# The last output shares regrouped by sign, the last store cut in two, and the table of the first products issued by ScalarE

### What does this kernel compute?

```python
def _attn_ref(x):
    X = np.fft.fft(x, axis=1)
    X = np.fft.fft(X, axis=2)
    return X.real.astype(np.float32)

def _moe_ref(x, w_in, w_out, alpha):          # (6016, 256), (256, 2048), (2048, 256), (2048,)
    h = x @ w_in
    g = np.maximum(h, 0.0) + alpha * np.minimum(h, 0.0)
    return (g @ w_out).astype(np.float32)

def _moe2_ref(x, w_in, w_out):
    h = x @ w_in
    g = h * (1.0 / (1.0 + np.exp(-h)))
    return (g @ w_out).astype(np.float32)
```

### What was edited?

Three things are changed. SyncE no longer loads the table dm; ScalarE issues both halves, after its first activation. Each piece of G takes both kinds q of one row half r before the other row half. And at the end the four last shares are taken sign by sign (0 and 2 for sign 1, then 1 and 3 for sign 0); sign 1 is copied and stored as before, while ScalarE copies both banks of sign 0, and each of them is stored by itself as soon as it is copied.

```diff
@@ SyncE
-            def load_dm(r):
-                sp.dma_start(dm[:, r], dmat[:, r]).then_inc(dm_in[r], 16)
-
-            load_dm(0)
             load_w(0)
-            load_dm(1)
             load_x(0)
             load_w(1)
...
             for c in range(NC):
                 if c + 2 < NC:
                     load_x3(c + 2)
-                store_y(2, c)
-            for s in range(2):
-                sp.wait_ge(y_stored[s], 16 * 2 * NC)
+                if c < NC - 1:
+                    store_y(2, c)
+            n = 2 * y_count(2, NC - 1)
+            sp.wait_ge(y_act, n + 1)
+            sp.wait_ge(y_dve, n + 1)
+            sp.dma_start(out[NC - 1, 1].rearrange("(t p) n -> p t n", p=P), y[:, 1]).then_inc(y_stored[1], 16)
+
+            sp.wait_ge(y_act, n + 2)
+            sp.dma_start(out[NC - 1, 0, 0:P, :], y[:, 0, 0, :]).then_inc(y_stored[0], 16)
+            sp.wait_ge(y_act, n + 3)
+            sp.dma_start(out[NC - 1, 0, P:, :], y[:, 0, 1, :]).then_inc(y_stored[0], 16)
+            sp.wait_ge(y_stored[0], 16 * (2 * NC + 1))
+            sp.wait_ge(y_stored[1], 16 * 2 * NC)
@@ TensorE
             def G_product(n):
-                for q in range(2):
-                    for r in range(KT):
-                        if n == 0 and q == 0:
-                            pe.wait_ge(dm_in[r], 16)
-                        if q == 0:
-                            pe.wait_ge(w_in[n][r], 16)
+                for r in range(KT):
+                    if n == 0:
+                        pe.wait_ge(dm_in[r], 16)
+                    pe.wait_ge(w_in[n][r], 16)
+                    for q in range(2):
                         last = nc.tensor.matmul(PS[:, 2 * n + q, :], dm[:, r, q, :], w_raw[:, n, r, :],
                                                 start=(r == 0), stop=(r == KT - 1))
-                    last.then_inc(G_done, 1)
+                        if r == KT - 1:
+                            last.then_inc(G_done, 1)
...
-            def share(c, p, n, first, final):
+            def share(c, p, n, first, final, half=None):
...
+                    if half is not None and t == 0:
+                        last.then_inc(half, 1)
                 last.then_inc(y2_done, 1)
...
             share(NC - 1, NPAIR - 1, 0, True, False)
+            share(NC - 1, NPAIR - 1, 2, False, True)
             share(NC - 1, NPAIR - 1, 1, True, False)
-            share(NC - 1, NPAIR - 1, 2, False, True)
-            share(NC - 1, NPAIR - 1, 3, False, True)
+            share(NC - 1, NPAIR - 1, 3, False, True, half_done)
@@ ScalarE
             nc.scalar.activation(cos_part[:, 0:1], not_mid[:, :], ACT.Copy)
+            for r in range(KT):
+                nc.scalar.dma_start(dm[:, r], dmat[:, r]).then_inc(dm_in[r], 16)
             G_evacuate(0)
...
-            evacuate(2, NC - 1)
+            done, n = 4 * NPAIR * NC, y_count(2, NC - 1)
+            act.wait_ge(y2_done, done - 2)
+            act.wait_ge(y_stored[1], 16 * n)
+            nc.scalar.activation(y[:, 1, 0, :], PS[:, 2, 0:CW], ACT.Copy).then_inc(y_act, 1)
+            act.wait_ge(half_done, 1)
+            act.wait_ge(y_stored[0], 16 * n)
+            nc.scalar.activation(y[:, 0, 0, :], PS[:, 0, 0:CW], ACT.Copy).then_inc(y_act, 1)
+            act.wait_ge(y2_done, done)
+            nc.scalar.activation(y[:, 0, 1, :], PS[:, 1, 0:CW], ACT.Copy).then_inc(y_act, 1)
@@ VectorE
-            evacuate(2, NC - 1)
+            done, n = 4 * NPAIR * NC, y_count(2, NC - 1)
+            dve.wait_ge(y2_done, done - 2)
+            dve.wait_ge(y_stored[1], 16 * n)
+            nc.vector.tensor_copy(y[:, 1, 1, :], PS[:, 3, 0:CW]).then_inc(y_dve, 1)
```

More of the change, by code:

```diff
@@ L234, in build @@
         silu_done, hi2_done, lo2_done = sem("silu_done"), sem("hi2_done"), sem("lo2_done")
-        y2_done, y_act, y_dve = sem("y2_done"), sem("y_act"), sem("y_dve")
+        y2_done, half_done, y_act, y_dve = sem("y2_done"), sem("half_done"), sem("y_act"), sem("y_dve")
         def halves(c, f, s):
```

### Where does the old version spend its time?

How to read it: one execution, slowest core, us unless ns; L and a number is a source line. 1 busy time by engine, 2 the same in 40 slices (tenths; PEclk the granted TensorE clock), 3 DMA queues, 4 the chain that set the end, 5 groups by cost and what they waited for, 6 DMA issues and landing times.

```text
span 943.7 us, 11662 instructions
## 1 busy us (share of the span) xinstructions
PE 936.9 (99%) x4030; PEld 758.0 (80%) x4030; DVE 559.2 (59%) x861; ACT 584.9 (62%) x1003; POOL 627.7 (67%) x569
## 2 busy tenths in 40 slices
PE   9999999999999999999999999999999999999997
PEld 4687888887788888888888888888888888888886
DVE  6899999886598888896433433344334333433332
ACT  4676766766476676675675565555555556555453
POOL 0398989888298898687678557556655655665443
PEclk9999999999999999999999999999999999999999
DMA  9411100100400100200300200110020011001001
GB/s 345 158 34 46 44 1 1 45 26 8 113 24 12 56 23 12 99 1 1 122 11 1 88 1 1 44 44 1 1 88 1 0 45 45 1 1 45 0 1 44
DMA packets 22949, 38.47 MB, mean 41 GB/s; under 512 B 4312, under 2 KB 18152, under 8 KB 22122
## 3 DMA queue, kind: packets, MB, share of 16 engines
q1 hardware_dynamic: 22890, 37.73, 11.8%
HBM read 25.36 MB, written 12.35 MB: 40 GB/s over the span
## 4 chain that ended last, share of the span: by engine, by line
PE 91%; DVE 0%; POOL 0%; issue 0%
PE PS L532 30%; PE PS L533 30%; PE PS L534 30%; PE PS L513 2%; POOL g_lo L1389 0%; DVE eo L1024 0%; DVE y L1082 0%
## 5 line engine op out<-in xcount | busy, mean ns | idle before, releaser
L1399 POOL TENSOR_TENSOR g_lo<-h,g_hi 128x502 fp32r<-128x502 f32 x192 | 247.5, 1290 | 196.1 <-ACT g_hi L914 192.8
L532 PE MATMUL PS<-g_lo,wo_hi 128*128 128x502 f32 x768 | 299.6, 390 | 0.3 <-POOL g_lo L1389 0.2
L533 PE MATMUL PS<-g_hi,wo_lo 128*128 128x502 f32 x768 | 298.9, 389 | 0.0
L534 PE MATMUL PS<-g_hi,wo_hi 128*128 128x502 f32 x768 | 297.7, 388 | 0.0
L1389 POOL TENSOR_TENSOR g_lo<-h,g_hi 128x502 fp32r<-128x502 f32 x192 | 243.8, 1293 | 76.2 <-ACT g_hi L881 67.1
L876 ACT ACTIVATE PS<-h,slope 128x502 f32<-128x502 f32 x192 | 123.5, 675 | 78.2 <-DVE h L1128 78.2
L532 PEld LDWEIGHTS PS<-g_lo,wo_hi 128*128 128x128 f32 x768 | 144.4, 188 | 32.1 <-issue 1.0
L534 PEld LDWEIGHTS PS<-g_hi,wo_hi 128*128 128x128 f32 x768 | 144.6, 188 | 30.5
L533 PEld LDWEIGHTS PS<-g_hi,wo_lo 128*128 128x128 f32 x768 | 144.3, 188 | 29.2
L900 ACT ACTIVATE h<-h 128x502 f32<-128x502 f32 x144 | 89.2, 619 | 108.5 <-DVE h L1160 104.6
L914 ACT ACTIVATE g_hi<-h 128x502 fp32r<-128x502 f32 x192 | 119.9, 625 | 53.9 <-PE PS L534 44.6
(11 more groups left out here) (140 smaller groups left out, 1153.2 us busy)
## 6 DMA issues: line engine op xcount, KB each, us to landing
xin<-xfold_dram SPq DMA_DIRECT2D x6, 1032.0 KB, 6.6
x_scratch<-y SPq DMA_DIRECT2D x12, 502.0 KB, 2.7
out_dram<-y SPq DMA_DIRECT2D x12, 502.0 KB, 3.7
stage<-w_out_dram SPq DMA_DIRECT2D x16, 256.0 KB, 2.9
trig_sb<-trig_dram SPq DMA_DIRECT2D x3, 754.0 KB, 13.1
w_raw<-w_in_dram SPq DMA_DIRECT2D x8, 256.0 KB, 6.4
x_even_raw<-x_scratch SPq DMA_DIRECT2D x3, 502.0 KB, 3.5
x_even_raw<-x_scratch SPq DMA_DIRECT2D x6, 251.0 KB, 3.9
```

Of the source, the lines that this page charges most:

```text
L532: nc.tensor.matmul(dst, a_hi, b_lo, start=first, stop=False, skip_group_check=more)
L533: nc.tensor.matmul(dst, a_lo, b_hi, start=False, stop=False, skip_group_check=more)
L534: last = nc.tensor.matmul(dst, a_hi, b_hi, start=False, stop=final, skip_group_check=more)
L1399: nc.gpsimd.tensor_tensor(g_lo[:, i, s, :], h[:, i, s, :], g_hi[:, i, s, :].bitcast(F32), ALU.subtract).then_inc(lo2_done, 1)
```

### How fast was the old version?

| what | value |
| --- | --- |
| time, median of 3 runs (range) | 945.57 us (944.85 to 946.6) |
| the profiled execution, its own time | 945.48 us |
| its span in the profile | 943.7 us |
| PE busy | 936.9 us (99%), 4030 matmuls |
| PEld busy | 758.0 us (80%) |
| DVE, ACT, POOL busy | 559.2, 584.9, 627.7 us (59%, 62%, 67%) |
| granted TensorE clock over the span | 0.999 |
| chain that ended last | PE 91% |

### What did the forecast say?

The prediction took TensorE to bound the kernel almost everywhere (936.9 of 943.7 us). It summed -0.9 us at the end and +0.3 at the start to -0.6, and forecast 944.9 us, range 943.7 to 946.2.

### Faster or slower?

The kernel needs nearly the same time, 0.22% more.

The kernel after takes 947.76 us (median of 15 runs, 946.83 to 948.82) against 946.03 (15 runs, 944.85 to 946.81): ratio 1.0022, 95% interval 1.0016 to 1.0029. The medians differ by 1.7 us; the ratio, which is worked out from all runs, makes it 2.1. That is slower, clear of the noise. The profiled execution took 947.82 us, with a span of 946.0, against 945.48 and 943.7.

The account below looks back on a forecast made before the run.

Parts of the forecast that it names:

- a queue of its own serves the table in 2.2 to 3.8 us: At the start, the table's first half alone in ScalarE's queue lands between 4.5 and 6.1, costing 0 to 1.2 us, likeliest 0.3.
- The issue time: At the start, ScalarE issues the table's first half after its activation (2.03 + 0.20), at about 2.25 us.
- The second half stalls nobody: At the start, the table's second half is wanted two passes later than before, so nothing waits for it; no cost.
- The weights and x, issued up to 0.9 us earlier, don't bind TensorE: At the start, SyncE's loads of weights and x go out up to 0.9 us earlier and don't hold TensorE up.
- The end, -0.9 us: After the last matmul, a smaller last store (251 KB) saves 0.8 us and ScalarE's copy alone some 0.09: -0.9 in sum.
- All idle time lies at the two ends, so the change can act only there: Whole kernel: TensorE is busy 936.9 of 943.7 us and idles only at start and end, where alone time can change.
- The way to slower: At the start, table at 6.1, full clock four passes later: +1.2 + 1.7 - 0.9, or 947.6 us; chance of slower 0.04.

### Why was the prediction wrong?

**What the measured time is due to.** The kernel became slower because the table of the first products, now issued by ScalarE at 1.62 us, landed at 9.17, and TensorE, with nothing else to do, stood still for 4.08 us. Moving only this issue into the kernel before gave 949.73 us, 4.1 more than the kernel before beside it; taking only it back from the kernel after gave 945.38, 2.4 less than the 947.76. The second figure is smaller; in the traces the new order of the products spares 1.4 us of the loss when the table is late, which fits. What made the landing late is the first load of x in SyncE's queue, issued at 1.65: with the same bytes issued at the same moment, but moved in pieces of 2064 bytes instead of 8256, the table landed at 5.36, and the kernel took 944.26 us.

**The step that failed: a queue of its own serves the table in 2.2 to 3.8 us.** The prediction took the two times that the table's halves had needed in SyncE's queue, the longer one behind two weight transfers, as bounds for a queue with nothing else in it, and got a landing between 4.5 and 6.1 and a cost of 0 to 1.2 us, likeliest 0.3. It took 7.55. The other queue isn't empty, and the core's 16 DMA engines serve both; from 7.0 to 9.0, while TensorE waited, they were full at 375 to 397 GB/s. In SyncE's queue the table's halves stood ahead of x by program order. In ScalarE's queue they stand beside it. The Trainium skill, DMA: Bandwidth & Descriptors, Queues, rings and completion order, says that each DMA engine "round-robins between the queue rows it has work for, at *packet* granularity", and that a packet is typically some 9 to 17 descriptors, so a turn there is more than one piece. The runs agree in that the length of the neighbour's pieces, and not its bytes alone, set the landing (9.17 against 5.36); how many pieces make a turn they don't show.

**The issue time was mis-sized the other way.** The prediction let ScalarE issue the table after its activation, at 2.25. The issue took place at 1.62, before the activation at 2.03, while ScalarE was still loading its table of functions (0.74 to 2.02). Being 0.6 us earlier than forecast didn't save it. With the issue ahead of everything, at 0.74, the table landed at 5.28 and TensorE waited for 0.18 us; that kernel took 944.39.

**The second half stalls nobody: right in the kernel after.** It landed at about 10.4, and with both kinds of one half taken first TensorE didn't need it before its fifth weight load, at 11.90. With the old order and the late table TensorE waited once more, ran at the low clock for longer, and stood 1.4 us later at the end of the first products. It isn't so in general: with x in short pieces the first half came at 5.36, and the second held the weight loads up until 7.49.

**The weights and x, issued up to 0.9 us earlier, don't bind TensorE: right here, because TensorE was late itself.** Issued 0.95 us earlier, x landed 0.86 later, at 9.53. In other profiled executions with the old start the second weights made TensorE wait for 0.59 and 1.20 us.

**The end, -0.9 us: seen in the traces, not in the medians.** The prediction expected 0.8 us from a last store of 251 KB in place of 502, and 0.1 from ScalarE copying alone. The last store landed 3.6 us after its issue in the kernel before and 2.4 in the kernel after; over all profiles it is 3.2 and 3.6 against 2.4 to 2.8. From the last matmul's end to the span's end the two profiled kernels with the old end have 4.9 and 4.3 us, and the six with the new end 3.4 to 3.9. But the kernel before with only the new end took 945.10 us against 945.38 (ratio 1.0001, 0.9992 to 1.001), so no gain was measured. Its one profiled execution had a start 1 us slower than that of the kernel before. Whether that is how the gain vanishes in most executions stays open. The whole change did gain where the table was in time beside an otherwise changed start: 944.39 with the table issued first and 944.26 with x in short pieces, ratios 0.9985 and 0.9987.

**All idle time lies at the two ends, so the change can act only there: not quite.** TensorE was 4.29 us late at its first product and 4.62 at the end of G, but only 3.76 at the start of phase 1. So some of its idle time lay in between, in the transform, and the late TensorE met about 0.9 us less of it. Without that the kernel would have been slower still.

**The way to slower.** The prediction named a late table and a clock that falls in the gap, and reached 947.6, close to the measured 947.76, by other terms: a landing at 6.1, 1.2 us of waiting and 1.7 of slow passes. Measured were a landing at 9.17, 4.1 us of waiting, and 0.3 us of slow passes against the profile of the kernel before, or 1.2 against that with the table back on SyncE. The closeness of the two times is luck: terms that were too small and too large cancelled. That the granted clock would fall, to 0.50, was right.

### What carries over to other kernels?

In this kernel the small load that everything waits for belongs at the head of the queue, or must be issued before the large loads start, whichever engine issues it; here a second queue gave it no precedence, and took away the order that one queue had. When two queues run together, look at the length of the contiguous pieces in the other one: cutting the pieces of a big neighbour to a quarter was worth 3.5 us here, as much as issuing the small load ahead of it (3.4). Before slow passes after idle time are given a price, look at what the same products cost in several executions without it: the same six weight loads took 2.2 to 3.1 us with the table in time at the head of SyncE's queue. A gain of 1 us at the end of a program can't be read from one pair of traces if its start varies by as much.

### What did the runs show of the hardware?

- A 128 KB transfer of 1 KB pieces took 2.2 us from issue to landing at the head of an idle queue system, 4.5 beside the first weight loads (pieces of 2048 bytes) issued at the same moment, and 7.55 when it was issued 0.88 us after those weights and a load of x with pieces of 8256 bytes came 0.03 us after it. With x's pieces cut to 2064 bytes it took 3.75.
- The 7.55 are more than turns of one piece against one piece would suggest: a half of the table is 8 pieces for each DMA engine, and much of the 512 KB of weights was there to take turns with. But it landed at 9.17, about when the whole megabyte of x did (9.53). Whether a turn holds several pieces, no run here tells.
- ScalarE issued its two DMAs at 1.62 and 2.05 while its load of the function table ran from 0.74 to 2.02. Put ahead of it in the program they went from 0.74 on, and the load of the function table moved to 1.67, to no harm for the time (944.39).
- A store of 251 KB to the output landed 2.4 to 2.8 us after its issue as the last of the program, one of 502 KB 3.2 and 3.6.
- Slow passes of the products also stand in rows with a granted clock of 1.00: the first weight loads of the kernel before came 0.75 and 0.77 us apart (5.97, 6.72, 7.49), and then 0.43.
- The same program start gave landings of the first x at 8.67, 8.69 and 9.81 us in three kernels.
